# Moving the k and q preparation of a chunk, and its DMA transpose, within and between units of a fused attention and MLP kernel

## The edit

In every turned unit VectorE prepares the second chunk's k (backward scan and product) in slot 0, behind the mask, where it did so in slot 1 behind the state; the state stays in slot 1. ScalarE splits that k into planes in slot 1 and makes the second check of alpha's range in slot 2; the two have changed places. SyncE issues the DMA transpose of that k ahead of the load of alpha for the next unit. During the last unit ahead of the turned ones, the second chunk of the first turned unit gets only its forward scan (in slot 7); its product with q is made in slot 1 of the first turned unit.

```diff
-ONE[3].next_k_slot, ONE[3].next_q_slot, ONE[3].rows_slot = 10, 7, 8
+ONE[3].next_k_slot, ONE[3].next_q_slot, ONE[3].rows_slot = 10, None, 8
@@ SyncE
             for u in ONE[3:]:
                 attending = ONE[u.n - 1]
+                if attending in REGULAR:
+                    turn_k(attending, 1)
                 load_a(u)
                 if attending in REGULAR:
-                    turn_k(attending, 1)
                     turn_y(attending, 0)
                     turn_k(attending, 2)
                     turn_y(attending, 1)
@@ ScalarE, side_regular
                 if slot == 1:
+                    split_k(u, 1)
+                if slot == 2:
                     check_below(u)
-                if slot == 2:
-                    split_k(u, 1)
                     split_y(u, 0)
@@ VectorE, side_one
                 if slot != 3 or u.n == 2:
                     prepare()
+                if slot == 7 and following in REGULAR:
+                    scan_forward(following, 1)
                 if slot == u.next_slot and following:
                     bound_alpha(following)
                     prepare_q(following, 0)
@@ VectorE, side_regular
                 if slot == 0:
                     mask(u, 0)
+                    prepare_k(u, 1)
                 if slot == 1:
                     next_state(u, 0)
-                    prepare_k(u, 1)
+                    if u is REGULAR[0]:
+                        scale_q(u, 1)
```

## What the kernel has to compute

```python
# gated linear attention, q k v alpha: (4, 8, 768, 48)
for t in range(S):
    state = alpha[:, :, t, :, None] * state + k[t] outer v[t]
    y[:, :, t] = q[t] @ state
x = y as (4, 768, 384)
# first MLP, 384 -> 1536 -> 384
xn = (x - mean) / sqrt(var + 1e-6) * g_ln
x  = x + relu(xn @ w_ch1) @ w_ch2
# second block: Fourier mixing, then an MLP of the same size
u  = x + real(fft(fft(x, axis=1), axis=2))
un = (u - mean) / sqrt(var + 1e-6)
out = u + relu(un @ w2_ch1) @ w2_ch2
```

## Baseline

| | |
|---|---|
| median of 3 runs | 741.39 us (740.4 to 742.62) |
| profiled execution, its own time | 739.56 us |
| its span | 737.7 us |
| PE busy | 728.8 us, 99% |
| PE weight load busy | 707.1 us, 96% |
| DVE busy | 457.3 us, 62% |
| ACT busy | 339.9 us, 46% |
| granted TensorE clock | 1.00 |

### One profiled run, no edit

One profiled execution on the slowest core, in us unless ns is written; L12 is line 12 of the kernel. 1 busy time (PEld: TensorE's weight loads), 2 busy tenths in 40 slices (PEclk: granted clock), 3 DMA queues, 4 the chain that ended last, 5 costly groups with the idle time before them and its releaser, 6 DMA issues.

```text
span 737.7 us, 16978 instructions
## 1 busy us (share of the span) xinstructions
PE 728.8 (99%) x6886; PEld 707.1 (96%) x6886; DVE 457.3 (62%) x1071; ACT 339.9 (46%) x562; POOL 60.4 (8%) x114
## 2 busy tenths in 40 slices
PE   8999999999999999999999999999999999999998
PEld 7899999899999999999999999999999999999998
DVE  7988877766678676775867854357433754343322
ACT  4453232667666576767544243152524334151511
POOL 3100000000000000000014001300021001200000
PEclk9999999999999999999999999999999999999999
DMA  9363224465564745556446220220204010020200
GB/s 253 115 178 81 70 70 111 109 146 103 114 139 128 147 120 122 116 139 179 102 132 208 74 65 33 95 76 1 33 33 140 32 32 32 0 63 1 54 12 32
DMA packets 91730, 68.08 MB, mean 92 GB/s; under 512 B 58708, under 2 KB 86600, under 8 KB 91656
## 3 DMA queue, kind: packets, MB, share of 16 engines
q1 hardware_dynamic: 91656, 67.06, 35.4%
HBM read 43.65 MB, written 13.37 MB: 77 GB/s over the span
## 4 chain that ended last, share of the span: by engine, by line
PE 89%; DVE 5%; DMA 3%; ACT 2%; issue 1%; SPq 0%; DVEq 0%; ACTq 0%
PE h L119 14%; PE acc L119 13%; PE h L121 13%; PE h L120 12%; PE acc L121 12%; PE acc L120 12%; PE side_bank L120 2%; PE side_bank L121 2%; PE side_bank L119 2%; PE side_bank L1747 2%; PE side_bank L1759 1%; DVE F_inv L1235 1%; DMA kT_planes<-k_planes 1%; PE side_bank L1832 1%; PE side_bank L1844 1%
## 5 line engine op out<-in xcount | busy, mean ns | idle before, releaser
L188 ACT ACTIVATE hT_high<-h 128x384 fp32r<-128x384 f32 (+1 forms) x204 | 96.1, 471 | 260.5 <-PE h L121 259.9
L193 DVE SCALAR_TENSOR_TENSOR hT_low<-h,hT_high 128x384 fp32r<-128x384 f32 (+1 forms) x204 | 108.4, 531 | 168.0 <-ACT hT_high L188 167.6
L119 PE MATMUL h<-xnT_high,w_high 128*128 128x384 f32 (+1 forms) x612 | 204.7, 335 | 1.1 <-DVE xnT_low L1349 0.7
L121 PE MATMUL h<-xnT_high,w_low 128*128 128x384 f32 (+1 forms) x612 | 199.3, 326 | 0.0
L120 PE MATMUL h<-xnT_low,w_high 128*128 128x384 f32 (+1 forms) x612 | 199.0, 325 | 0.0
L119 PE MATMUL acc<-w_high,hT_high 128*128 128x384 f32 x576 | 194.7, 338 | 0.0
L121 PE MATMUL acc<-w_high,hT_low 128*128 128x384 f32 x576 | 192.8, 335 | 0.0
L120 PE MATMUL acc<-w_low,hT_high 128*128 128x384 f32 x576 | 192.5, 334 | 0.0
L119 PEld LDWEIGHTS h<-xnT_high,w_high 128*128 128x128 f32 x612 | 115.1, 188 | 4.8 <-issue 1.7
L120 PEld LDWEIGHTS h<-xnT_low,w_high 128*128 128x128 f32 x612 | 115.3, 188 | 0.0
L121 PEld LDWEIGHTS h<-xnT_high,w_low 128*128 128x128 f32 x612 | 115.1, 188 | 0.0
(11 more groups left out here) (164 smaller groups left out, 819.0 us busy)
## 6 DMA issues: line engine op xcount, KB each, us to landing
stage<-w_dram SPq DMA_DIRECT2D x24, 384.0 KB, 3.6
x_scratch<-x_unit SPq DMA_DIRECT2D x8, 576.0 KB, 5.0
a_in<-alpha_dram SPq DMA_DIRECT2D x6, 672.0 KB, 5.3
q_in<-q_dram SPq DMA_DIRECT2D x6, 672.0 KB, 5.9
k_in<-k_dram SPq DMA_DIRECT2D x6, 672.0 KB, 7.3
v_in<-v_dram SPq DMA_DIRECT2D x6, 576.0 KB, 4.1
xb<-x_scratch SPq DMA_DIRECT2D x4, 576.0 KB, 4.1
xb<-x_turned SPq DMA_DIRECT2D x4, 576.0 KB, 7.4
```

Source lines behind the costliest of these rows:

```text
L119: pe.matmul(out, wh, xh, start=start, stop=False)
L121: return pe.matmul(out, wl, xh, start=False, stop=stop)
L188: act.activation(self.hT[0][:, j % H_SLOTS, 0:u.cols], self.hps[j % H_BANKS][:, 0:u.cols], ACT.Relu).then_inc(self.h_high, 1)
L193: dve.scalar_tensor_tensor(out=self.hT[1][:, j % H_SLOTS, 0:u.cols], in0=self.hps[j % H_BANKS][:, 0:u.cols], scalar=0.0, in1=self.hT[0][:, ...
```

## Expected

The prediction took TensorE, 99% busy, to bound the kernel. Gains of 0.5 us (k_div), 0.6 us (xnT_low) and 0.2 us (k_divT) summed to 1.3 us, giving 740.1 us, with a range of 738.5 to 741.9.

## Measured

The edit hardly moved the run time (-0.21%).

The changed kernel takes 739.82 us (median of 17 runs, 738.07 to 740.7) against 741.38 us of the kernel before (17 runs, 739.75 to 743.19). The ratio is 0.9979 with a 95% interval of 0.9971 to 0.9988, that is 1.56 us less, with 0.9 to 2.2 us as bounds.

A forecast was written before the change was run, and what follows sets the result against it.

The forecast's parts named there:

- TensorE bounds the kernel: Whole kernel: TensorE is 99% busy at a granted clock of 1.00, so it sets the time.
- only its gaps can be won: TensorE: no matmul is removed, so only three idle gaps can be won, of 0.7, 0.5 and 0.2 us.
- The gap for k_div: First turned unit, second chunk: k_div would be ready near 136.9 us, ahead of the scores, so 0.5 us goes.
- The wait for xnT_low: Input of an MLP unit: its 0.7 us wait shrinks by 0.6 us, as a 0.69 us q product leaves VectorE.
- VectorE was busy without a gap up to that wait: Unit ahead: VectorE has no idle time from the 0.69 us q product to the xnT_low wait, which shrinks about as much.
- The 0.2 us for k_divT: TensorE's one wait for k_divT, 0.2 us, goes because the transpose of k leaves some 2 us earlier.
- The state step, moved back: First turned unit: the state sum is there near 138.1 us, still 1 us before the carried outputs start at 139.13.
- Everything else that moves is on engines with room: Operations moved beyond the terms counted: they sit on engines with room, so they add nothing to the 1.3 us sum.

## Review

### Why the prediction was right, and where its terms were off

The kernel became 1.56 us faster, 0.21% (0.9 to 2.2 us), where 1.3 us was forecast; measured a second time, in another group of runs, the same change gave 0.9988 of before (0.9978 to 0.9998), 0.9 us. The main cause is VectorE's order. The second chunk's k is prepared in slot 0, in a stretch where VectorE had been idle for 1.2 to 1.8 us, and so TensorE no longer waits for k_div ahead of the second scores (the products of q_mul and k_div of the second chunk) in any of the five turned units. By the starts of TensorE's instructions this is worth 1.22 us, or 1.4 us with 0.2 us that the second state increments come sooner. With only VectorE's list changed, the q part included, the kernel took 739.28 us, 0.9979 of before (0.9968 to 0.9991), which is the ratio of the whole change. The k part without the q part measured 0.9992 (0.9981 to 1.0003), too close to no change to show its gain by the time.

- That TensorE bounds the kernel and that only its gaps can be won was right. Measured by the starts of its instructions, three stretches became shorter by 0.35, 0.73 and 0.49 us, which add up to 1.57 us.
- The gap for k_div was put at 0.5 us, from the list of waits, and in one unit. It was worth 1.22 us: 0.73 us in the first turned unit and 0.11 to 0.13 us in each of the four others. The list had none of the latter, because the row of the matmuls ahead, whose end is modelled, covers them (a row from 185.45 lasting 0.67 us, the next from 186.06; in the changed kernel the same two start 0.48 us apart). That all five units waited was shown by 0.9 us of extra scans ahead of k_div in the kernel before: TensorE's second scores came 0.88 to 0.89 us later in each of the five, and the kernel was 4.3 us slower. This is the term that was mis-sized most.
- The wait for xnT_low was to shrink by 0.6 us, nearly the whole 0.69 us of the q product taken out ahead of it. It shrank by 0.35 us. The step that failed is that VectorE was busy without a gap up to that wait. With the product gone it waits 0.37 us for ScalarE's copy of the attention's output, and so moves forward by less. Nor was it busy up to the end: in the kernel before it was idle for 1.26 us just ahead of xnT_low, until ScalarE's xnT_high was there. The product mattered still, because xnT_high stands behind ScalarE's split of a k_div that VectorE makes after that product. With this part alone the kernel measured 0.9999 of before (0.9989 to 1.0008), too small to be seen in the time.
- The 0.2 us for k_divT was to go because k's transpose leaves earlier. That was a misreading of the list: the wait stood ahead of the third state increment of the fourth turned unit (at 291.08 us), and the change moves the second chunk's k. Waits for the third k_divT differ from run to run: 1.0 us in one unit in one trace of the changed kernel, none in another of the same kernel. The second k's transpose did leave 2.8 us earlier, but before the change the second increments had been at most 0.1 us late. In the last turned unit the change even costs something: its transpose now leaves 0.54 us behind a load of 384 KB, takes 6.7 us instead of 4.35 us, and the increments come 0.16 us late in one trace and 0.52 us in the other.
- The state step, moved back, was judged to keep 1 us of room. It does: the state sum is ready at 183.61 us and the matmuls that read it start at 184.72 us. With 0.9 us more work in front of it they did not start later; the kernel got 1.5 us slower by other ways, not the 4.5 us that five units without room would cost. Of the 1.5 us, 0.41 us is the q product in the first turned unit; the trace also has 2.6 us of waits for k_divT, and how much of these comes from the extra work is open. This room comes from slot 0: with k ahead of the state but in slot 1, the matmuls waited for the state sum instead, 0.74 us in the first unit, and nothing was won (1.0009 of before, 1.0 to 1.0018).
- "Everything else that moves is on engines with room" was too loose. ScalarE's early split of k delays its range check, and SyncE's load of alpha waits for that check. With that load put back ahead of the transpose of k, the transpose took 6.66 us in one unit against a median of 3.0, TensorE waited 4.9 us in five places, and the kernel took 744.16 us, 1.0049 of before. It is SyncE's new order that keeps ScalarE's from costing 5 us; no gain of the two together beyond VectorE's part is shown.

The total came out close by luck, since errors stood against each other: 0.7 us too little for k_div, 0.25 us too much for xnT_low and 0.2 us too much for k_divT, beside waits behind slow transposes that the prediction did not have.

What still waits is the third k: its split stands behind a join that waits for another transpose in ScalarE's list. The Trainium skill, in "PSUM — Partial Sum Buffer", section "Engine vs sequencer instructions", calls the queues of ScalarE and VectorE strict FIFO. The trace agrees: the split began at 193.44 us, behind the first half of a join that the transpose landing at 192.47 us released. With the split ahead of the join the kernel took 738.02 us, 0.9968 of before (0.9956 to 0.998). This interval overlaps that of the changed kernel, so the further 0.8 us is likely and not certain; in the traces the third k's wait was gone.

### What to carry to other kernels

When an engine is 99% busy, measure its gaps as the distance between the starts of two neighbouring groups, in units that wait and in units that don't; the list of idle time missed 0.7 us of the 1.2 that k_div cost. Move work into a stretch where its engine is idle and check what comes later for it: the same reordering paid in slot 0 and won nothing in slot 1. And when one list is reordered, follow what waits in the other lists, the DMA issues above all; a load started just ahead of a short transfer on the path can take back more than the reordering wins.

### What was not expected of the hardware

A transpose of the 112x1024 two-byte tile lands after 2.9 us at the least and after 3.0 us in the median of the changed kernel, but after 5.1 to 6.7 us when it is issued 0.4 to 0.5 us behind a load of 672 KB. The distance doesn't fix the time: 2.1 us behind that load it took 3.4, 4.4 and 5.9 us in three units of one trace. Slow ones occur in the changed kernel as well: 6.7 us behind three loads of 384 KB, 4.5 us with no load issued in the 7 us before it, and 5.4 us for a transpose of y issued 1.45 us behind the load of 672 KB. Why a transpose with no load just ahead of it is slow in one trace and not in another stays open. How long TensorE then waits for k_divT differs between two profiles of one kernel: 1.4 us are listed in one and none in the other, which is as much as the whole gain; so one pair of traces (737.7 and 737.4 us) could not show it, while 17 runs of each and the starts within the units could.
